# Identity products in the waits of TensorE at the start of an attention and in a router

## The diff under test

TensorE gets products of the identity matrix (128 x 128, float32) with itself, at five places, into a PSUM range whose content nobody reads at that time (in the attention that of the first score head, in the router the bank of the tile's output). In the attention there are 40 behind the waits for the constants and ahead of the first phase sum, 15 between the second phase sum and the first decay sum, and 40 between the second decay sum and the third phase sum. In the router there are 32 ahead of the map products and 25 behind them, ahead of the turn of the first gathered tile. Nothing waits for them by a semaphore; TensorE's own later work stands behind them in its order.

```diff
@@ -768,6 +768,11 @@
                     pe.wait_ge(r_done, n)
                 pe.matmul(psL, causal[:], logr[:, u], start=True, stop=True).then_inc(l_made, 1)
 
+            def idle_products(count):
+
+                for i in range(count):
+                    pe.matmul(psS[:, 0], ident[:], ident[:], start=True, stop=True)
+
             pe.wait_ge(en_ready, 1)
             for a in range(NPAIR):
                 ins = pe.transpose(psE[:, a], en_wide[:, a], ident[0:E, 0:E])
@@ -775,10 +780,13 @@
             pe.wait_ge(init, 1)
             pe.wait_ge(cleared, 1)
             pe.wait_ge(back_ready, 1)
+            idle_products(40)
             phase_sum(0)
             phase_sum(1)
+            idle_products(15)
             decay_sum(0)
             decay_sum(1)
+            idle_products(40)
             phase_sum(2)
             turn_qk(0, 0)
             update(0)
@@ -1186,12 +1194,18 @@
                                             start=n + c == 0, stop=n == 2 and c == FC - 1)
                 ins.then_inc(y_made, 1)
 
+            def idle_products(count):
+
+                for i in range(count):
+                    pe.matmul(banks[5][:, 0:P], ident[:], ident[:], start=True, stop=True)
+
             pe.wait_ge(hot, 1)
             pe.matmul(psR, router.upper_less[:], onehot.rearrange("p e i -> p (e i)"), start=True, stop=False)
             pe.wait_ge(hot, 2)
             pe.matmul(psC, router.ones_m[:], incl[:, :, NI - 1], start=True, stop=True).then_inc(counted, 1)
             pe.matmul(psR, router.ones_m[:], incl.rearrange("p e i -> p (e i)"), start=False, stop=True
                       ).then_inc(ranked, 1)
+            idle_products(32)
 
             for i in range(NI):
                 if i % SPAN == 0:
@@ -1199,6 +1213,7 @@
                 ins = pe.matmul(psM, lo_hot[:, i], hi_val[:, i].rearrange("p a g -> p (a g)"), start=i == 0,
                                 stop=i == NI - 1)
             ins.then_inc(mapped, 1)
+            idle_products(25)
             pe.wait_ge(known, 1)
             turn_x(0, 0)
             up(0, 0)
```

## The program it belongs to

```python
def _attn_ref(q, k, v, a_re, a_im):          # q, k, v, a: (4, 8, 768, 48)
    mag = np.sqrt(a_re * a_re + a_im * a_im)
    scale = np.minimum(mag, 0.999) / (mag + 1e-06)
    a_re_n, a_im_n = (a_re * scale, a_im * scale)
    for t in range(S):                        # a state of 48 x 48 for each head
        new_re = ar * S_re - ai * S_im
        new_im = ar * S_im + ai * S_re
        S_re, S_im = (new_re + kv, new_im)    # kv = k[t] outer v[t]
        y[:, :, t] = np.einsum('bhd,bhde->bhe', q[:, :, t], S_re)

def _moe_ref(x, expert_emb, tau, w1, w2):     # 3072 tokens of 384, 8 experts, hidden 1024
    logits = xn @ en.T / tau                  # x and the embeddings normalised
    expert_idx = np.argmax(logits, axis=1)
    gate_w = probs[np.arange(N), expert_idx]  # softmax
    for e in range(E):
        h = np.maximum(x[mask] @ w1[e], 0.0)
        out[mask] = gate_w[mask, None] * (h @ w2[e])

def _moe2_ref(x, w1, w2, w3, w_out):          # hidden 768
    h = np.maximum(np.maximum(x @ w1, x @ w2), x @ w3)
    return h @ w_out

reference: moe2(moe(attn(...)))
```

## Where the time went without the edit

| | before |
|---|---|
| median of 3 runs | 903.54 us (902.94 to 906.05) |
| the profiled execution | 904.94 us, span 903.2 us |
| TensorE busy | 830.4 us (92%) |
| VectorE, ScalarE, GpSimd busy | 491.0, 376.1, 180.5 us |
| granted TensorE clock, mean | 0.973 |
| up product of the first tile, of the second (18 products each) | 7.26 us, 4.46 us |
| chain that ended last | almost all of it TensorE, in the last stage |

### Profiler output for the unedited kernel

The page is one execution under the profiler, slowest core; times in us unless marked ns, Lnnn a source line. Parts: engine busy times, 40 slices in busy tenths (PEclk is TensorE's granted clock), DMA queues, the critical chain, the costliest instruction groups (busy, mean ns, idle before and its releaser), DMA issues. The chain is left out here.

```text
span 903.2 us, 16249 instructions
## 1 busy us (share of the span) xinstructions
PE 830.4 (92%) x5552; PEld 724.3 (80%) x5553; DVE 491.0 (54%) x794; ACT 376.1 (42%) x583; POOL 180.5 (20%) x239
## 2 busy tenths in 40 slices
PE   2789999999919999999999999979999999999996
PEld 0567888888807899899989999868888888888886
DVE  4799999998577455455455332624332333323322
ACT  6898899998335334334324221422111111111110
POOL 4113222321011322322322221130011021202011
PEclk9799999999958999999999999999999999999999
DMA  9565676657404551451954111011001010100000
GB/s 180 102 123 125 124 147 130 132 142 181 166 26 168 190 185 36 183 183 35 174 149 142 41 47 61 27 36 35 10 28 43 18 44 19 50 17 17 9 27 35
DMA packets 172852, 81.05 MB, mean 90 GB/s; under 512 B 149188, under 2 KB 164428, under 8 KB 172792
## 3 DMA queue, kind: packets, MB, share of 16 engines
q1 hardware_dynamic: 166520, 63.30, 28.1%
q0 software_dynamic: 6272, 16.94, 6.7%
HBM read 64.40 MB, written 15.79 MB: 89 GB/s over the span
## 5 line engine op out<-in xcount | busy, mean ns | idle before, releaser
L1703 PE MATMUL ebank<-yT,w_part 128*128 128x512 f32 x648 | 158.2, 398 | 4.5 <-PEq L1000 4.5
L1703 PEld LDWEIGHTS ebank<-yT,w_part 128*128 128x128 f32 x648 | 123.2, 190 | 33.7 <-issue 4.9
L1152 PE MATMUL ebank<-w_part,xT 128*128 x558 | 141.6, 408 | 2.6 <-DVE xT L1294 1.4
L1184 PE MATMUL ebank<-w_part,hidT 128*128 x744 | 136.0, 338 | 2.1 <-DVE hidT L1305 2.1
L1184 PEld LDWEIGHTS ebank<-w_part,hidT 128*128 128x128 f32 x744 | 131.3, 188 | 5.3 <-issue 2.8
L1152 PEld LDWEIGHTS ebank<-w_part,xT 128*128 128x128 f32 x558 | 106.0, 194 | 26.4 <-issue 3.4
L1242 ACT ACTIVATE hidT<-ebank 128x512 fp32r<-128x512 f32 x62 | 33.7, 595 | 152.8 <-PE ebank L1166 152.7
L1856 ACT ACTIVATE top<-ebank 128x512 f32<-128x512 f32 x36 | 21.4, 598 | 153.8 <-PE ebank L1703 140.9
L1880 DVE TENSOR_TENSOR top<-ebank,top 128x512 f32<-128x512 f32 x36 | 24.9, 692 | 109.7 <-PE ebank L1703 99.3
L1775 POOL DMA_INDIRECT out_dram<-ob,token x24 | 23.3, 970 | 240.4 <-DVE ob L1900 240.4
L1703 PE MATMUL ebank<-yT,c_hi 128*128 128x512 f32 x216 | 62.4, 398 | 0.0
(11 more groups left out here) (239 smaller groups left out, 1498.6 us busy)
## 6 DMA issues: line engine op xcount, KB each, us to landing
wbuf<-in_moe_w_dram SPq DMA_DIRECT2D x16, 1536.0 KB, 8.8
yt<-y_rows SPq DMA_DIRECT2D x6, 770.0 KB
are<-in_a_re_dram SPq DMA_DIRECT2D x12, 384.0 KB, 3.7
aim<-in_a_im_dram SPq DMA_DIRECT2D x12, 384.0 KB, 5.1
kt<-in_k_dram SPq DMA_DIRECT2D x12, 384.0 KB, 4.2
qt<-in_q_dram SPq DMA_DIRECT2D x12, 384.0 KB, 5.7
vt<-in_v_dram SPq DMA_DIRECT2D x12, 384.0 KB, 4.2
x_rows<-xo SPq DMA_DIRECT2D x24, 192.0 KB, 3.3
```

The source lines that it names most:

```text
L1152: ins = pe.matmul(psH[b][:], xT[x_part][:, p, k], w1s[w_part][:, bass.ds(half, 1), k, b * BANK:(b + 1) * BANK].rearrange("p a f -> p (a f) ...
L1184: ins = pe.matmul(psY, hidT[h_part][:, c], w2s[w_part][:, bass.ds(half, 1), c].rearrange("p a d -> p (a d)"), start=n + c == 0, stop=n == ...
L1703: ins = pe.matmul(self.psU[f % 2][j][:], self.weight(j, a)[:, k, f * P:(f + 1) * P], self.yT(p, b)[:, k], start=n + k == 0, stop=n == 2 an ...
```

## Expected

It took the attention's start as a chain through TensorE, ScalarE and VectorE, with VectorE full behind it. Attention +12.5 us and router -1.2 us made +11.3 us, about 915 us; it predicted 914.5 us, 908.5 to 920.5, slower 0.92.

## Timing with the edit

The edit cost 1.4% of the run time.

The changed kernel takes 916.64 us (median of 4 runs, 913.93 to 918.06) beside 904.09 us for the kernel before on the same chip (4 runs, 902.94 to 906.05). The ratio is 1.0135, 95% interval 1.0116 to 1.0154, so 12.2 us slower (1.35% of 904.09), between 10.5 and 13.9. The profiled executions have spans of 914.7 and 903.2 us, 11.5 us apart.

A forecast was written before the change was run, and what follows sets the result against it.

The forecast's parts named there:

- the sum said 11.3: Whole kernel: +12.5 us in the attention and -1.2 us in the router, together +11.3 us, about 915 us.
- Price and rise of the clock: First 40 products, attention start: 0.22 us each warm, 0.43 cold, about 6 us to the rise; 14 cold, 26 warm, 11.7 us.
- The two phase sums win 1.5 us: Attention start: the two phase sums behind the first 40 products win 1.5 us.
- the 15 products cost 2.5 us: Ahead of the first decay sum: 15 products take 3.3 us and hold it back, about 2.5 us on the chain.
- The last 40 reach 3 us past their gap: Ahead of the third phase sum: the last 40 products take 8.8 us against a gap of 5.75 us, 3 us more.
- The warm turns and scores give back 3 us: Attention, behind the last 40 products: turns and scores run warm and give back about 3 us.
- VectorE is full behind the start: Behind the attention's first turns: VectorE busy 10.00 of 10 us at 50 to 60 us, so a start delay cannot hide.
- The attention's sum: All three groups in the attention, with what warm work gives back: +12.5 us.
- The router gains 1.2 us net: Router: first expert product about 4.5 us instead of 7.26, its turn 0.4 us less; -1.2 us net of the delays.
- the 32 products: Router, ahead of the map products: 14 cold, 10 us in a gap of 6.23 us; the map 1.4 us late.
- The other steps there: Router: 25 products 5.5 us in a 4.93 us gap, 0.6 more; turn 0.4 less; first expert product about 4.5 us.
- The strongest way to the other side: Identity products at half price nearly fit their gaps; warm clock saves 3 us each in attention and router, about 900 us; faster 0.04.

## Review

### Why the prediction was right

It said 914.5 us with 908.5 to 920.5, against 903.54; measured are 916.64 us against 904.09, and by the traces 11.5 us between the two spans where the sum said 11.3.

The main cause: 40 identity products stand behind a wait that is over and ahead of the first phase sum, and ScalarE and VectorE have nothing else to do until that sum is made. They took 11.77 us (from 15.88 us on), and that sum came 11.32 us late, at 27.49 in place of 16.17 us. With this group alone the kernel was 9.4 us slower; with the same 40 products begun ahead of the wait, and everything else of the change kept, the first phase sum came 7.60 us earlier than in the changed kernel and the kernel was 3.1 us slower than before in place of 12.2 us.

Point by point:

- *Price and rise of the clock: 0.22 us warm, 0.43 us cold, 14 of the 40 cold, 11.7 us.* The size was right: 11.77, 11.70 and 11.20 us in three kernels. From one product's start to the next the traces have 0.223 us warm and 0.427 us cold, and 13, 12 and 10 of the 40 were cold. The prediction read the price off the rows of 384 columns (0.81 and 1.62 us); a third of these would be 0.27 and 0.54 us, more than a product then took, so its figures were better than the working that it gives for them. The Trainium skill, TensorE: Matmul & The Clock Gate, Part 1, says that "the default state is throttled, and activity releases the throttle"; the trace agrees, with the same sum of 384 columns at 1.62 us when TensorE came from rest and at 0.81 us behind the products.
- *The two phase sums win 1.5 us, the 15 products cost 2.5 us.* Right: the sums took 0.81 and 0.88 us in place of 1.62 us each, 1.55 us less, which leaves 9.77 us of the first phase sum's 11.32; at the exponential of the first decay sum the delay was 12.28 us, 2.51 us more.
- *The last 40 reach 3 us past their gap.* Right: 9.09 us long, and the delay went from 12.28 to 15.31 us, 3.03 us more.
- *The warm turns and scores give back 3 us.* Right: 15.31 went to 12.40 us, 2.91 us. With 24 products alone in that gap the same stretch was again 2.91 us shorter.
- *VectorE is full behind the start, so that the delay has nothing to hide in.* Right: 12.40 us behind at the first scores, 12.37 us at the last product of the attention, 200 us on. Before the change VectorE was busy for 39.3 to 39.6 of every 40 us from 80 to 200 us, and TensorE for 38.5 to 38.6, so that neither had room for 12 us; which of the two holds the pace is not shown. The attention's sum was +12.5 us (its terms make 12.7).
- *The router gains 1.2 us net.* This term was mis-sized: it gained 2.62 us (12.25 us behind at its first product, 9.63 us at the second up product), and 2.63 us with the router's products alone. The step that failed is the 32 products: forecast were 14 cold ones and 10 us, so that the map would be 1.4 us late. They took 8.91 us, with 8 cold, and ended 0.4 us ahead of the last map operands, which VectorE had ready at 276.51 us; the map was done at 276.92 us, 12.1 us behind, not later than the delay that came in with it. In two other kernels the same 32 products took 8.66 us (7 cold) and 9.44 us (10 cold). The six microseconds to the rise of the clock were taken from one place of the trace and did not hold for another. The other steps there stood: the 25 products took 5.83 us against a gap of 4.93 us and cost 0.57 us, the turn 0.38 us less, the first up product 2.80 us less.
- *What is left.* 12.4 less 2.6 is 9.8 us at the second up product; from 9.63 us it grew again to 11.51 us at the last stage's steady part. That stretch has no part of the change in it, and in six kernels whose program is the same there it took from 316.4 to 322.2 us, one execution each. So the close hit of the sum (11.3 against 11.5 us) is in part luck: a router term 1.4 us too small in its gain, and 1.9 us of scatter behind it.

The strongest way to the other side, an identity product of half the price, did not come: nor would it have made the first group free, as that stood behind its wait.

### What to carry to other kernels

Filler work for an engine's clock costs nothing here where it stands ahead of the wait that it is to bridge and ends before that wait does (32 products in the router, with the map done 10.20 us behind the router's first product in place of 10.19 us). Behind a wait that is over it is plain delay, and where the engine feeds the one chain of a start and has little room behind it, that delay reaches the end. Moving 40 products across one wait brought the first scores 7.6 us forward (and the kernel from 12.2 to 3.1 us slower), more than all that the warm clock gave back (2.9 us in the attention, 2.6 us net in the router). Size such filler with the cold price (0.43 us a product here) for what comes before the rise of the clock, and with the latest rise that traces show: a group counted at the warm price overran its gap by 1.9 us when the clock was late.

### What the runs showed that was not expected

The rise of the clock does not come at a fixed point of the program. With the same instructions ahead of it, the fourth sum of the attention took 0.88 us in the kernel before and 1.62 us in the kernel with the 24 products. Of the 32 products in the router 7 to 10 were cold, of the 40 at the start 10 to 13. And the first up product of the tiles took 7.26, 6.91 and 5.98 us in three kernels that are the same there, and any gain from a warm clock is measured against a cost that itself changes from execution to execution.

The clock column can't be read at the very start. Windows of the kernel before:

```profile
15.00:20.00 5.00, 2.57 (x4) 1.01 (x4) 3.52 (x7) 3.26 (x4) 0.00 (x0) 1.00 1.33 220
...
26.00:28.00 2.00, 0.00 (x0) 0.00 (x0) 2.00 (x5) 1.97 (x3) 0.00 (x0) 0.50 0.91 185
```

It shows 1.00 (the value behind POOL's) at 15 to 20 us, where two sums of 384 columns took 1.62 us each, twice their warm 0.81 us. Durations of an instruction that comes back later tell the level there, and the column only from its first fall on.
